# The handover from attention to the first product group: order of weight loads, steps and banks

**Profile.** One profiled execution on the slowest core, in us unless ns is written; L12 is line 12 of the kernel. 1 busy time (PEld: TensorE's weight loads), 2 busy tenths in 40 slices (PEclk: granted clock), 3 DMA queues, 4 the chain that ended last, 5 costly groups with the idle time before them and its releaser, 6 DMA issues.

```text
span 1014.5 us, 14727 instructions
## 1 busy us (share of the span) xinstructions
PE 999.5 (99%) x5676; PEld 889.5 (88%) x5677; DVE 426.9 (42%) x1212; ACT 304.4 (30%) x724; POOL 69.1 (7%) x96
## 2 busy tenths in 40 slices
PE   9999999999999999999999999999999999999998
PEld 6776878999999999999999889899999999999997
DVE  5886553222223523264737836444223522222221
ACT  6887433112212412121422512213112411111110
POOL 0000000000000000122403303311000000000000
PEclk9998589999999999999999999999999999999999
DMA  9950011221033432403435522431332422202200
GB/s 255 276 147 11 11 55 51 78 78 72 7 120 105 136 125 94 128 13 125 141 105 170 194 89 79 156 110 63 110 135 59 160 94 94 94 1 94 94 32 31
DMA packets 67223, 101.15 MB, mean 100 GB/s; under 512 B 27186, under 2 KB 34834, under 8 KB 67155
## 3 DMA queue, kind: packets, MB, share of 16 engines
q1 hardware_dynamic: 63666, 90.46, 27.7%
q0 software_dynamic: 3200, 9.45, 3.1%
q10 hardware_dynamic: 288, 0.31, 0.1%
HBM read 67.17 MB, written 33.03 MB: 99 GB/s over the span
## 4 chain that ended last, share of the span: by engine, by line
PE 92%; DVE 3%; issue 2%; ACT 1%; DMA 1%; POOL 1%; SPq 0%; DVEq 0%; ACTq 0%; POOLq 0%
PE pair_bank L1163 13%; PE pair_bank L1165 13%; PE pair_bank L1164 13%; PE bank L1186 12%; PE bank L1187 12%; PE bank L1185 12%; PE bank L1058 3%; PE pair_bank L1036 3%; PE bank L1232 2%; PE bank L1046 2%; PE bank L1249 1%; PE bank L1084 1%; PE bank L1260 1%; PE bank L1068 1%; PE bank L1201 1%
## 5 line engine op out<-in xcount | busy, mean ns | idle before, releaser
L795 DVE SCALAR_TENSOR_TENSOR hl<-pair_bank,hh 128x384 fp32r<-128x384 f32 x192 | 106.9, 557 | 519.2 <-ACT hh L542 519.2
L542 ACT ACTIVATE hh<-pair_bank 128x384 fp32r<-128x384 f32 x192 | 94.3, 491 | 625.1 <-PE pair_bank L1165 625.1
L1163 PE MATMUL pair_bank<-uh,w1h 128*128 128x384 f32 x768 | 260.4, 339 | 1.7 <-DVE ul L790 1.7
L1165 PE MATMUL pair_bank<-uh,w1l 128*128 128x384 f32 x768 | 259.1, 337 | 0.0
L1164 PE MATMUL pair_bank<-ul,w1h 128*128 128x384 f32 x768 | 258.2, 336 | 0.0
L1185 PE MATMUL bank<-w2h,hh 128*128 128x512 f32 x576 | 226.7, 394 | 0.9 <-DVE hl L795 0.9
L1187 PE MATMUL bank<-w2h,hl 128*128 128x512 f32 x576 | 227.5, 395 | 0.0
L1186 PE MATMUL bank<-w2l,hh 128*128 128x512 f32 x576 | 227.1, 394 | 0.0
L1163 PEld LDWEIGHTS pair_bank<-uh,w1h 128*128 128x128 f32 x768 | 144.4, 188 | 10.0 <-DVE ul L790 2.1
L1164 PEld LDWEIGHTS pair_bank<-ul,w1h 128*128 128x128 f32 x768 | 144.4, 188 | 7.0
L1165 PEld LDWEIGHTS pair_bank<-uh,w1l 128*128 128x128 f32 x768 | 144.2, 188 | 0.0
(11 more groups left out here) (106 smaller groups left out, 813.9 us busy)
## 6 DMA issues: line engine op xcount, KB each, us to landing
wraw<-w SPq DMA_DIRECT2D x64, 256.0 KB, 3.6
half<-res SPq DMA_DIRECT2D x36, 256.0 KB, 2.1
res<-half SPq DMA_DIRECT2D x12, 768.0 KB, 5.7
u_in<-un_t SPq DMA_DIRECT2D x12, 768.0 KB, 4.7
u_t<-acts SPq DMA_DIRECT2D x4, 1152.0 KB, 5.0
u_in<-u_t SPq DMA_DIRECT2D x6, 768.0 KB, 6.2
mixed<-res SPq DMA_DIRECT2D x18, 256.0 KB, 2.1
x<-mixed POOLq DMA_DIRECT2D x24, 192.0 KB, 5.5
```

What stands on the lines that cost most here:

```text
L542: nc.scalar.activation(hh[:, s % 2, :], hid_bank[s % 2][:, 0:GT], ACT.Relu).then_inc(s_hh, 1)
L795: nc.vector.scalar_tensor_tensor(hl[:, s % 2, :], hid_bank[s % 2][:, 0:GT], 0.0, hh[:, s % 2, :].bitcast(f32), ALU.max, ALU.subtract).then ...
L1163: mm(dst, w1h[:, f, c, :], uh[i][:, c, :], start=(c == 0), stop=False)
L1165: ins = mm(dst, w1l[:, f, c, :], uh[i][:, c, :], start=False, stop=(c == CT - 1))
```

**Old kernel.**

| what | value |
| --- | --- |
| time, median of 3 runs | 1014.84 us (1014.39 to 1017.05) |
| the profiled execution, its own time | 1016.31 us |
| span of the profiled execution | 1014.5 us |
| TensorE (PE) busy | 999.5 us, 99% of the span |
| VectorE (DVE) busy | 426.9 us, 42% |
| ScalarE (ACT) busy | 304.4 us, 30% |
| DMA, mean | 100 GB/s |
| longest single PE wait between 80 and 180 us | 2.3 us, ended by DVE at 94.37 us |

**Task.**

```python
x = attention(q, k, v)                      # (4, 576, 512)
h = x.transpose(0, 2, 1) @ U @ V            # mix along tokens, rank 32
u = x + h.transpose(0, 2, 1)
x = u + np.maximum(u @ w_ch1, 0) @ w_ch2    # 512 -> 2048 -> 512
u = x + np.real(fft(fft(x, axis=1), axis=2))
un = (u - mean(u)) / np.sqrt(var(u) + 1e-6)
out = u + np.maximum(un @ w2_ch1, 0) @ w2_ch2
```

**Change tried.** The first four weight pieces are issued between the inputs of the second batch and those of the third, instead of after those of the fourth. The last mix split leaves its place ahead of the product steps and goes into the first one, behind the rectified low part and two weight pieces; the last four spreads and additions go one step later. The early chunks are divided as 1, 1, 1, 2, 2 over the five draining steps, with one behind the gather; before it was 1, 2, 2, 2, 1. The transposes that fill `res` wait for the last addition only for the third tile. Two PSUM banks change roles: the bank of the gather goes from the output banks to the side banks, the one of the attention result the other way.

```diff
--- before.py
+++ after.py
@@ -200,7 +200,7 @@
         bank = [pair_bank[:, i, :] for i in range(2)]
         bank += [ctx.enter_context(nc.psum_tensor(f"bank{i}", [P, 512], f32)) for i in range(2, 8)]
         g_bank, xt_bank, o_bank, h_bank, pt_bank = bank[3:]
-        hid_bank, out_bank, side_bank = (bank[0], bank[1]), (bank[2], bank[3], bank[7]), (bank[4], bank[5], bank[6])
+        hid_bank, out_bank, side_bank = (bank[0], bank[1]), (bank[2], bank[5], bank[7]), (bank[4], bank[3], bank[6])
 
         def sem(name):
             return ctx.enter_context(nc.semaphore(name))
@@ -375,10 +375,13 @@
             for g in range(3):
                 sp.dma_start(v3raw[RANK * g:RANK * g + RANK, :], v_mix).then_inc(s_const2, 16)
             for b in range(1, BATCH):
+                if b == 2:
+                    for i in range(RING):
+                        load_piece(i)
                 for h in range(2):
                     load_qk(b, h)
                     load_v(b, h)
-            for i in range(PP):
+            for i in range(RING, PP):
                 load_piece(i)
 
             for s in range(STEPS + 1):
@@ -984,7 +987,6 @@
             for n in range(5):
                 dve_step(n, BATCH, False, True)
             take_parts(BATCH - 1, 1)
-            mix_split(BATCH - 1, 1)
             weight_low(2)
 
             for s in range(STEPS):
@@ -996,8 +998,10 @@
                 if group == 0:
                     for i in range(3 + 2 * f, min(5 + 2 * f, PP)):
                         weight_low(i)
-                    if f < CT:
-                        add_u(BATCH - 1, CT + f)
+                    if f == 0:
+                        mix_split(BATCH - 1, 1)
+                    if 1 <= f <= CT:
+                        add_u(BATCH - 1, CT + f - 1)
                 elif s + FP >= PASS_STEPS:
                     q, j = (s + FP) // PASS_STEPS, (s + FP) % PASS_STEPS
                     for i in pieces_at(j) if q < PASSES else ():
@@ -1193,8 +1197,7 @@
                 pe.wait_ge(s_u, CH * (batches_of(group)[1] + 1))
                 if n >= 3:
                     pe.wait_ge(s_turned, n - 2)
-                else:
-                    pe.wait_ge(s_mix, 2 * BATCH)
+                elif n == 2:
                     pe.wait_ge(s_u, CH * BATCH)
                 c0 = GT * group + P * t
                 for c in range(CT):
@@ -1274,8 +1277,8 @@
 
             def before_output(s):
                 group, f = s // FP, s % FP
-                if s < CT:
-                    spread(BATCH - 1, CT + s)
+                if 1 <= s <= CT:
+                    spread(BATCH - 1, CT + s - 1)
                 if group < NG and 3 <= f < 3 + TILES:
                     turn(TILES * group + f - 3)
                 for b in range(BATCH):
@@ -1307,10 +1310,11 @@
             early = [(0, c) for c in range(CT)] + [(1, c) for c in range(CT)]
             for n in range(5):
                 pe_step(n, BATCH, False, True)
-                for s, c in early[n and 2 * n - 1:2 * n + 1]:
+                for s, c in early[(0, 1, 2, 3, 5)[n]:(1, 2, 3, 5, 7)[n]]:
                     hidden_chunk(s, c)
             pe.wait_ge(s_xt_sb, NQ * BATCH)
             gather(BATCH - 1, 1)
+            hidden_chunk(*early[-1])
             for s in range(STEPS):
                 if 1 < s + 1 < STEPS:
                     hidden(s + 1)
```

**After the run.** New time over old: 0.997, so close to no change.

The changed kernel takes 1012.92 us, the median of 20 runs (1007.53 to 1016.05); the kernel before takes 1014.7 us, the median of 20 runs (1009.9 to 1020.5). The ratio is 0.997, with a 95% interval of 0.9955 to 0.9984. The span of the profiled execution is 1012.3 us (its own time 1014.11), where it was 1014.5 us.

The account below looks back on a forecast made before the run. After the start the kernel was taken to run at TensorE's pace, gaining only handover idle time: 1.5 + 0.7 + about 0.4, less 0.4, about 2.2 us. From 1014.8 us this gave 1012.6 us, range 1009.5 to 1015.5.

Parts of the forecast that it names:

- The sum of 2.2 us from the handover: Handover from attention to the first product group: TensorE idle time removed, 1.5 + 0.7 + about 0.4, less 0.4, about 2.2 us.
- the two low parts that end sooner: Before the first output product: without the mix split ahead, weight piece's and rectified low parts end about 1.5 us earlier.
- 0.7 us for the transposes: Transposes at the handover: the first two no longer wait for the last addition, saving 0.7 us of TensorE idle time.
- the moved chunk: Behind the gather: the early product chunk moved there fills most of the remaining idle time, about 0.4 us gained.
- where chunks are missing: Two attention steps each lose a chunk of filler and may show 0.2 to 0.5 us of idle; 0.4 us subtracted.
- The loads: Earlier weight loads: nothing by themselves; all four pieces land before use near 92 us, third batch's inputs about 4 us later.
- the fall stayed: After the 2.3 us stall, which stays in the kernel: the same fall of the granted clock, to 0.50, is expected.
- The other branch: If shifted starts spared the clock's fall, about 10 us more would go.
- The way to the slower side: Thinner filler leaves TensorE at half clock some 10 us longer, at about half the pace: 1018 us; chance of slower 0.11.

**Why the prediction was right, and where a step was mis-sized.**

**The cause.** The change gains because VectorE, which works in program order, no longer makes the last mix split (two operations of 0.42 us and the wait for the gather) ahead of the low part of the weight piece and the rectified low part, for which the first output product waits. From the last attention product to the first output product it took 8.50 us before and 6.81 us after; 0.7 us more go because the first transposes don't wait for the last addition. With the mix split put later, with the later spreads, the banks and that wait, but with the old loads and the old division of the early chunks (the products put ahead into the steps that drain attention), the kernel is 2.1 us under the kernel before at equal clock (standard error 0.4 us). "Equal clock" is a fit over 85 runs with 0.53 us for each 0.001 of the mean granted clock. The whole change comes out at 2.1 us as well, though its runs were timed apart, on a chip not on record; with only the loads put back it is 2.2 us, on the same chip as the kernel before. On a base on which the clock stays near full, the two stretches are 8.51 and 6.80 us, and the kernels 996.9 us without the change and 995.15 us with it, on two different chips. The exchange of the two banks belongs to the later mix split: in the code the gather's bank was one of the three that the output products write. No run has the one without the other.

**The sum of 2.2 us from the handover held.** Its terms were 1.5 us for the two low parts that end sooner, 0.7 us for the transposes, 0.4 us for the moved chunk, and 0.4 us lost where chunks are missing. The trace gives 1.7 us for the first, third and fourth together and 0.7 us for the second, and 2.6 us of TensorE idle time in 140 to 160 us is down to none. The whole kernel shows 2.1 us at equal clock, so some 0.3 us of this are not found again at the end; the runs don't resolve that.

**The two mis-sized terms of that sum.** With the old division of the early chunks, the stretch is 6.56 us instead of 8.50 us: the low parts that end sooner are worth 1.9 us, not 1.5. The chunks, forecast at nothing net, cost 0.25 us: the stretch is 6.81 us with them divided anew. In the drain the step that lost a chunk is as long as it was (2.78 us between the last two attention products), with 0.43 us of idle instead of 0.18 us. The two errors partly cancel: 1.7 us net, where 1.5 was forecast.

**The loads: nothing, as forecast.** The first piece is used near 92 us, and the DMA engines are at a share of 0.01 from 80 to 90 us, before and after. With the loads moved alone the kernel took 1015.52 us against 1013.27 us, and 1014.4 against 1014.2 us at equal clock. No input came late: TensorE is busy 59.69 of the 60 us from 20 us on, before and after.

**The clock: the fall stayed.** The forecast was that the stall of 2.3 us near 92 us stays and the clock falls behind it; so it did, in the stall or within 1.2 us of its end, in every trace of a kernel that kept the stall. The other branch, "about 10 us more" if the fall were spared, was not run: no kernel kept the stall and had the clock full. The slope gives the same size, as an estimate beyond the clocks of those runs: 19 x 0.53 us = 10 us from 0.981 to 1.000. What the forecast did not see is that more can be had. With VectorE's low parts made one attention step later, the stall went, the clock stayed at 1.00, and 17.8 us went. Half the clock also hides stalls: VectorE waited for ScalarE's high parts in step after step (in the kernel before 1.8 us near 92 us, then up to 2.0 us four times, and 2.6 us near 118 us). At half clock TensorE was slow enough to cover the later ones; in an execution in which the clock had come back, TensorE stood idle for 3.7 us of 10. By the slope about 7 of the 17.8 us are the clock and 10 the stalls, an estimate; the division was not measured.

**The way to the slower side was priced too high.** The forecast put 10 us more at half clock at "about half the pace", for 1018 us, some 5 us. By the slope, 0.001 of mean clock is 2.0 us at half clock, so 10 us more of it cost 2.6 us here, an estimate.

**The size of the result, and the luck in it.** The medians differ by 1.8 us, the ratio says 3.0 us (1.6 to 4.6 us). At equal clock it is 2.1 us. The rest may be how many runs of either side had the clock back early: of the 20 runs after, 6 had 0.990 or more and took 1007.5 to 1009 us, the other 14 took 1012 to 1016 us; of the 20 runs before no clocks are on record, and 3 took less than 1012 us. That share also differed for one and the same kernel (16 of 29 runs at 0.988 or more on one chip, 3 of 9 on another), so it is not shown to belong to the change; nor is it excluded that it has a part in it. The forecast of 1012.6 us took the kernel before at 1014.8 us from three runs. Its median was 1014.7 us in the runs beside the changed kernel, but 1013.27 us on another chip, so that a forecast within 0.3 us of the measured time is luck; the 2 us are not.

**What to carry to other kernels.**

Where one engine makes the high part of a number and a second one the low part, try the low part one step behind the high one in the second engine's order. Here VectorE otherwise stood still for up to 2.6 us until ScalarE came to the high part, and TensorE behind it for 2.3 us. At a handover between stages, list what the first product of the next stage waits for, and let nothing else stand ahead of it on the engines that make it. When a kernel has runs at two levels of clock, compare at equal clock, or on a base where the clock is full: here the fit priced 2 us to 0.4 us where the runs of one kernel lay 8 us apart, and on the base with the late low parts four or five runs lay 2 to 3 us apart. Compare on one chip.

**What the runs showed of the hardware that was not expected.**

A stall of 2.3 us was enough to bring the granted clock from 1.00 (2.4 GHz) to 0.50 (1.2 GHz), and so were two waits of 0.97 and 0.92 us, with one product between them, in one of four runs of a kernel. At half clock the attention steps stayed there for 38 us in two executions (of the kernel before, and of the one with only the loads moved) and came back after 3 to 14 us in three others of nearly the same kernel, only to fall again at the next stall. The clock also fell in the Fourier stage, for some 3 us, in four of the eight profiled executions. In the changed kernel it looks like this (stretch; busy time of PE, PEld, DVE, ACT and POOL; granted clock; DMA share; GB/s):

```profile
570.00:580.00 10.00, 7.92 (x40) 6.58 (x38) 9.53 (x18) 4.89 (x11) 2.27 (x2) 1.00 0.29 94
580.00:590.00 10.00, 8.41 (x41) 7.99 (x42) 3.48 (x7) 1.70 (x4) 0.00 (x0) 0.83 0.70 236
```

TensorE is idle for 2.08 us in 570 to 580 and 1.59 us in 580 to 590, and the clock is 0.83 in the second. The length of the waits does not decide it: the two longest there are 1.98 and 1.69 us in this trace and 1.39 and 1.69 us in another in which the clock fell, and 1.73 and 1.70 us in the kernel before and 1.86 and 1.71 us in the one with the late low parts, in which it stayed at 1.00.

The Trainium skill, in "TensorE: Matmul & The Clock Gate", section "What's actually happening", says that the array's clock follows how busy the engine has been recently, and that the monitor runs freely, not from the kernel's start. The traces agree with the first: each fall stands in a stall or just behind one, and with the low parts late, where no wait is longer than 0.4 us, the clock is 1.00 in 90 to 145 us. The second would account for like stalls that drop the clock in some runs and not in others, as in the Fourier stage and in the one of four runs above; no run here shows the monitor itself.
